# Expert weights moved to the first group, a split moved to GpSimd, and two reorderings at the ends of the matmul chain

## The diff under test

Four parts. The experts' weights are computed in the first group's `front` on DVE, with one reduction and with the reciprocal written to PSUM. The subtraction for `x_lo` of block 0 goes from DVE to POOL, behind the `r_sc` operations of the same group. ACT makes the first two `h_hi` ahead of the copy of the last `y`. In the last unit, which is written out and no longer a loop on PE and DVE, the last two up products stand together; the last two tiles keep `h` in its bank and are not copied to `h_raw` (which takes the reduced angle), and the last tile's `h_lo` is made on DVE. Declarations are left out here.

```diff
         ps_mix = ps[:, 5, Q * HC + Q * QUAD:Q * HC + 2 * Q * QUAD].rearrange("p (q c) -> p q c", c=QUAD)
+        ps_inv = ps[:, 5, Q * HC + 2 * Q * QUAD:Q * HC + 2 * Q * QUAD + N // 128]
...
                 if isinstance(c, int) and c == NC - 1:
+                    pool.wait_ge(x_hi_done, q)
+                    nc.gpsimd.tensor_tensor(x_lo[:, q - 1, 0:TB], x_lo[:, q - 1, 0:TB].bitcast(F32),
+                                            x_hi[:, q - 1, 0:TB].bitcast(F32), ALU.subtract).then_inc(x_ready, 1)
...
             def gated_unit(u, more, first=False):
-                for k in range(TILES):
+                for k in range(TILES if more else TILES - 1):
...
                 split_high(0, 1, i)
+            def relu_high(u, k):
+                t = TILES * u + k
+                act.wait_ge(h_up, t + 1)
+                act.wait_ge(h_down, t + 1)
+                nc.scalar.activation(h_hi[k % HB][:, :], ps[:, k % 2, :], ACT.Relu).then_inc(relu_hi, 1)
+            relu_high(0, 0)
+            relu_high(0, 1)
...
                 for k in range(TILES):
-                    t = TILES * u + k
-                    act.wait_ge(h_up, t + 1)
-                    act.wait_ge(h_down, t + 1)
-                    nc.scalar.activation(h_hi[k % HB][:, :], ps[:, k % 2, :], ACT.Relu).then_inc(relu_hi, 1)
+                    if not (first and k < 2):
+                        relu_high(u, k)
...
                                          bias=round_sb[:, 0:1]).then_inc(turns, 1)
-                    nc.scalar.activation(h_raw[k % HB][:, :], ps[:, k % 2, :], ACT.Copy).then_inc(h_copied, 1)
+                    if more or k < TILES - 2:
+                        nc.scalar.activation(h_raw[k % HB][:, :], ps[:, k % 2, :], ACT.Copy).then_inc(h_copied, 1)
...
                 step(nc.vector.tensor_tensor(pw_dn[:, :, C - 2 * n:C - n], pw_dn[:, :, C - n:C], by, ALU.mult))
-            nc.vector.tensor_copy(dp_sum[:, 4, 0:1], w_sq[:, 0, 0:1]).then_inc(tables, 1)
+            nc.vector.tensor_copy(dp_sum[:, 1, 0:1], w_sq[:, 0, 0:1]).then_inc(tables, 1)
             def expert_weights():
                 dve.wait_ge(dp_in, 16)
-                step(nc.vector.tensor_tensor(dp_sum[:, 0, :], dp_sb[:, 0, :], dp_sb[:, 1, :], ALU.add))
-                step(nc.vector.tensor_tensor(dp_sum[:, 1, :], dp_sum[:, 0, :], dp_sb[:, 2, :], ALU.add))
-                step(nc.vector.tensor_tensor(dp_sum[:, 2, :], dp_sum[:, 1, :], dp_sb[:, 3, :], ALU.add))
-                step(nc.vector.tensor_scalar(dp_sum[:, 0, :], dp_sum[:, 2, :], 1e-9, None, ALU.add))
-                step(nc.vector.reciprocal(dp_sum[:, 1, :], dp_sum[:, 0, :]))
+                step(nc.vector.tensor_reduce(dp_sum[:, 0, :], dp_sb[:, :, :].rearrange("p e i -> p i e"),
+                                             mybir.AxisListType.X, ALU.add))
+                step(nc.vector.tensor_scalar(dp_sum[:, 0, :], dp_sum[:, 0, :], 1e-9, None, ALU.add))
+                step(nc.vector.reciprocal(ps_inv, dp_sum[:, 0, :]))
                 nc.vector.tensor_tensor(p_sb[:, :, :], dp_sb[:, :, :],
-                                        dp_sum[:, 1, :].unsqueeze(1).broadcast_to([128, E, N // 128]),
+                                        ps_inv.unsqueeze(1).broadcast_to([128, E, N // 128]),
...
                                         ALU.mult).then_inc(r_st_done, 1)
-                if split:
-                    split_x(*split)
+                if first:
+                    expert_weights()
...
             dve.wait_ge(consts_in, 16 * 2)
-            front(0, 0)
+            front(0, 0, first=True)
...
                     more = q < Q - 1 or not last
-                    split = (0, q) if last else None
                     if more:
-                        front(c, q + 1, q < Q - 2 or not last, split)
+                        front(c, q + 1, q < Q - 2 or not last)
...
                         new_state(c, q)
-            attention_block(0, False)
-            expert_weights()
-            with dve.Fori(1, NC - 1) as c:
+            with dve.Fori(0, NC - 1) as c:
...
             expert_unit(UNITS1 - 1, False, True)
-            def angle(t, k):
+            def angle(t, k, kept=False):
                 a, h = h_ang[k % HB][:, :], ps[:, k % 2, :]
+                left = h_raw[k % HB][:, :] if kept else h
                 dve.wait_ge(turns, t + 1)
                 nc.vector.tensor_scalar(a, a, -ROUND, None, ALU.add).then_inc(whole, 1)
                 dve.wait_ge(whole, t + 1)
-                dve.wait_ge(h_copied, t + 1)
-                nc.vector.scalar_tensor_tensor(h, a, -TWO_PI_A, h, ALU.mult, ALU.add).then_inc(reduced, 1)
+                if not kept:
+                    dve.wait_ge(h_copied, t + 1)
+                nc.vector.scalar_tensor_tensor(left, a, -TWO_PI_A, h, ALU.mult, ALU.add).then_inc(reduced, 1)
                 dve.wait_ge(reduced, t + 1)
-                nc.vector.scalar_tensor_tensor(a, a, -TWO_PI_B, h, ALU.mult, ALU.add).then_inc(bank_free, 1)
-            def gate(t, k):
+                nc.vector.scalar_tensor_tensor(a, a, -TWO_PI_B, left, ALU.mult, ALU.add).then_inc(bank_free, 1)
+            def gate(t, k, kept=False):
                 dve.wait_ge(cos_done, t + 1)
-                nc.vector.tensor_tensor(h_ang[k % HB][:, :], h_ang[k % HB][:, :], h_raw[k % HB][:, :],
-                                        ALU.mult).then_inc(gated, 1)
+                h = ps[:, k % 2, :] if kept else h_raw[k % HB][:, :]
+                nc.vector.tensor_tensor(h_ang[k % HB][:, :], h_ang[k % HB][:, :], h, ALU.mult).then_inc(gated, 1)
...
                                         ALU.add).then_inc(sums_free, 1)
-            def cos_unit(u, first):
+            def cos_unit(u, first, last=False):
                 for k in range(TILES):
                     t = TILES * (u - UNITS1) + k
-                    angle(t, k)
+                    angle(t, k, last and k >= TILES - 2)
                     if not (first and k == 0):
-                        gate(t - 1, k - 1)
+                        gate(t - 1, k - 1, last and k - 1 >= TILES - 2)
...
             cos_unit(UNITS1, True)
-            with dve.Fori(UNITS1 + 1, UNITS) as u:
+            with dve.Fori(UNITS1 + 1, UNITS - 1) as u:
                 cos_unit(u, False)
-            gate(TILES * UNITS2 - 1, TILES - 1)
+            cos_unit(UNITS - 1, False, last=True)
+            gate(TILES * UNITS2 - 1, TILES - 1, True)
+            dve.wait_ge(gated_hi, TILES * UNITS2)
+            nc.vector.tensor_tensor(h_lo[(TILES - 1) % HB][:, :], h_ang[(TILES - 1) % HB][:, :],
+                                    h_hi[(TILES - 1) % HB][:, :].bitcast(F32), ALU.subtract).then_inc(last_low, 1)
...
             def down_product(t, parity, k, final=False):
-                pe.wait_ge(gated_lo, t + 1)
+                if final:
+                    pe.wait_ge(last_low, 1)
+                else:
+                    pe.wait_ge(gated_lo, t + 1)
...
                             pe.wait_ge(x2_ready, NC * u + blk + 1)
-                    up_product(t, parity, k, blk * TB)
+                    if not (final and k == 2 * FT - 1):
+                        up_product(t, parity, k, blk * TB)
+                    if final and k == 2 * FT - 2:
+                        up_product(t + 1, parity, k + 1, blk * TB)
...
                     down_product(t - LAG, parity, (k - LAG) % (2 * FT))
-            def unit(u, parity, first=False):
+            def unit(u, parity, first=False, last=False):
                 two_blocks(u, parity, 0, True, first)
+                if last:
+                    two_blocks(u, parity, 1, False, False)
+                    two_blocks(u, parity, 2, False, False, final=True)
+                    return
...
                 unit(2 * i + 2, 0)
-            unit(UNITS - 1, 1)
+            unit(UNITS - 1, 1, last=True)
```

More of the change, by code:

```diff
@@ L155, in build @@
         dp_sb = sb("dp_sb", [128, E, N // 128])
-        dp_sum = sb("dp_sum", [128, 5, N // 128])
+        dp_sum = sb("dp_sum", [128, 2, N // 128])
         p_sb = sb("p_sb", [128, E, N // 128])
@@ L246, in build @@
         gated_lo = sem("gated_lo")
+        last_low = sem("last_low")
         final_down = sem("final_down")
@@ L719, in mix_k, with front @@
                         ALU.mult).then_inc(mix_done, 1)
-            def front(c, q, more=True, split=None):
+            def front(c, q, more=True, first=False):
                 c, q = c + q // Q, q % Q
@@ L1053, in down_product, with two_blocks @@
                     last.then_inc(h_down, 1)
-            def two_blocks(u, parity, pair, head, first):
+            def two_blocks(u, parity, pair, head, first, final=False):
                 for k in range(2 * FT):
```

## What the kernel has to compute

```python
for t in range(S):                                   # B, H, S, D = 4, 8, 768, 48
    cur = np.einsum('bhd,bhe->bhde', u[None] * kt, vt)
    y[:, :, t] = np.einsum('bhd,bhde->bhe', rt, state + cur)
    state = w[None, :, :, None] * state + np.einsum('bhd,bhe->bhde', kt, vt)
...
p = domain_probs / (domain_probs.sum(-1, keepdims=True) + 1e-09)   # (3072, 4)
for e in range(E):                                   # w1 (4, 384, 1024), w2 (4, 1024, 384)
    h = np.maximum(x @ w1[e], 0.0)
    out += p[:, e:e + 1] * (h @ w2[e])
...
h = x @ w_in                                         # (384, 2048)
g = h * np.cos(h)
return (g @ w_out).astype(np.float32)
```

## The kernel as it stood

| what | before |
|---|---|
| time, median of 3 | 1376.53 us |
| profiled execution: its time | 1376.45 us |
| profiled execution: its span | 1374.9 us |
| PE busy | 1353.7 us (98%) |
| DVE / ACT / POOL busy | 763.0 / 566.3 / 408.2 us |
| granted TensorE clock, mean | 0.999 of full speed |
| POOL `r_sc`, 128x512, 96 of them (L388) | 1385 ns each |
| POOL subtraction into `w_split`, 72 of them (L407) | 1481 ns each |
| POOL subtraction into `h_lo`, 96 of them (L443) | 1301 ns each |
| up product (L1037), 9 matmuls, in the chain that ended last | 2.04 us |

### One profiled run, no edit

One profiled execution on the slowest core, in us unless ns is written; L12 is line 12 of the kernel. 1 busy time (PEld: TensorE's weight loads), 2 busy tenths in 40 slices (PEclk: granted clock), 3 DMA queues, 4 the chain that ended last, 5 costly groups with the idle time before them and its releaser, 6 DMA issues.

```text
span 1374.9 us, 25694 instructions
## 1 busy us (share of the span) xinstructions
PE 1353.7 (98%) x9558; PEld 1132.6 (82%) x9558; DVE 763.0 (55%) x1115; ACT 566.3 (41%) x1043; POOL 408.2 (30%) x303
## 2 busy tenths in 40 slices
PE   8799989999999999999999999999999999999998
PEld 6799978888888888888888888888888888888886
DVE  7899955533333344333333344344677677776766
ACT  4566653211211112111121111122577777777775
POOL 8799961101101101101001011011264344344333
PEclk9999999999999999999999999999999999999999
DMA  7667730111101101101101101101000000000011
GB/s 278 218 224 258 254 102 8 44 40 39 38 16 39 38 15 38 43 18 38 38 15 38 38 15 38 40 24 55 3 23 23 0 23 23 0 23 0 23 46 69
DMA packets 24119, 79.37 MB, mean 58 GB/s; under 512 B 3984, under 2 KB 4112, under 8 KB 21008
## 3 DMA queue, kind: packets, MB, share of 16 engines
q1 hardware_dynamic: 23936, 78.88, 17.1%
q10 hardware_dynamic: 144, 0.00, 0.0%
HBM read 69.38 MB, written 4.77 MB: 54 GB/s over the span
## 4 chain that ended last, share of the span: by engine, by line
PE 94%; DVE 3%; issue 2%; ACT 1%; DVEq 0%; POOLq 0%; POOL 0%; ACTq 0%
PE ps L1037 43%; PE ps L1047 42%; PE ps L946 3%; PE ps L985 2%; PE ps L1014 1%; PE ps L1006 1%; DVE k_mix L716 1%; PE ps L919 1%; DVE k_sc L690 1%; PE ps L974 1%; PE ps L1027 0%; ACT a_half L516 0%; DVE r_late L706 0%; DVE acc L908 0%; DVE a_half L745 0%
## 5 line engine op out<-in xcount | busy, mean ns | idle before, releaser
L1047 PE MATMUL ps<-h_hi,w_split 128*128 128x512 f32 x1728 | 579.1, 389 | 1.7 <-POOL h_lo L443 1.7
L1037 PE MATMUL ps<-x_hi,w_split 128*128 (+1 forms) x1728 | 578.7, 389 | 1.9 <-DVE h_lo L787 1.9
L787 DVE SCALAR_TENSOR_TENSOR h_lo<-ps,h_hi 128x512 fp32r<-128x512 f32 x192 | 132.8, 692 | 470.3 <-ACT h_hi L579 470.3
L1047 PEld LDWEIGHTS ps<-h_hi,w_split 128*128 128x128 f32 x1728 | 324.3, 188 | 70.4 <-POOL h_lo L443 3.0
L1037 PEld LDWEIGHTS ps<-x_hi,w_split 128*128 128x128 f32 x1728 | 324.3, 188 | 69.7 <-DVE h_lo L787 2.2
L579 ACT ACTIVATE h_hi<-ps 128x512 fp32r<-128x512 f32 x192 | 114.9, 598 | 619.9 <-PE ps L1037 619.9
L1047 PE MATMUL ps<-h_lo,w_split 128*128 128x512 f32 x864 | 336.2, 389 | 0.0
L1037 PE MATMUL ps<-x_lo,w_split 128*128 (+1 forms) x864 | 336.1, 389 | 0.0
L407 POOL TENSOR_TENSOR w_split<-w_raw,w_split 128x512 f32 (+1 forms) x72 | 106.5, 1481 | 689.7 <-ACT w_split L534 689.6
L443 POOL TENSOR_TENSOR h_lo<-h_ang,h_hi 128x512 fp32r<-128x512 f32 x96 | 124.9, 1301 | 251.8 <-ACT h_hi L603 251.8
L1037 PEld LDWEIGHTS ps<-x_lo,w_split 128*128 128x128 f32 x864 | 162.2, 188 | 33.6
(11 more groups left out here) (75 smaller groups left out, 961.3 us busy)
## 6 DMA issues: line engine op xcount, KB each, us to landing
rk<-rk_groups SPq DMA_DIRECT2D x24, 1280.0 KB, 5.6
p_bc<-p_rows SPq DMA_DIRECT2D x48, 256.0 KB, 3.2
w_raw<-w_up SPq DMA_DIRECT2D x12, 768.0 KB, 4.9
w_raw<-w_dn SPq DMA_DIRECT2D x12, 768.0 KB, 5.6
vv<-v_groups SPq DMA_DIRECT2D x24, 256.0 KB, 3.0
out<-acc SPq DMA_DIRECT2D x5, 768.0 KB, 3.8
x_lo<-y_sb SPq DMA_DIRECT2D x36, 96.0 KB, 2.5
x_lo<-y_sb SPq DMA_DIRECT2D x12, 64.0 KB, 2.3
```

What stands on the lines that cost most here:

```text
L787: nc.vector.scalar_tensor_tensor(h_lo[k % HB][:, :], ps[:, k % 2, :], 0.0, h_hi[k % HB][:, :].bitcast(F32), ALU.max, ALU.subtract).then_in ...
L1037: last = nc.tensor.matmul(ps[:, k % 2, :], up(parity, w, i, k % FT), x[:, i, ds(col, TB)], start=i == 0 and n == 0, stop=i == KT - 1 and n ...
L1047: last = nc.tensor.matmul(ps_acc[half][:, m, :], down(parity, w, ft, m), h[k % HB][:, :], start=ft == 0 and n == 0, stop=ft == FT - 1 and ...
```

## Measured

Change in run time: -0.57%.

The changed kernel takes 1368.62 us (median of 4 runs, 1367.2 to 1370.21) against 1376.8 us for the kernel before (median of 4, 1375.64 to 1378.27): a ratio of 0.9943, 95% interval 0.993 to 0.9956. The forecast was 1368.1 us within 1365.0 to 1371.5 us. The profiled execution took 1367.2 us, the quickest of the four, with a span of 1365.6 us.

What follows compares the result with a forecast made beforehand. TensorE, busy 98% of the span, was taken as the bound, so only its holes could be won: 4.4 + 0 + 1.9 + 2.1 = 8.4 us saved, giving 1368.1 us, 8 times in 10 within 1365.0 to 1371.5 us.

Steps and rivals of the forecast that it cites:

- the experts' weights: Behind the first block, they hold VectorE 4.83 us while the next group's scaled k waits; change forecast to save 4.4 us.
- nearly vanish: First group: VectorE idles 1.79 us at 16.56 us, so the fewer, shorter weight operations should cost almost nothing there.
- The split of x: Last block: VectorE's 1.76 us split takes about 1.3 us on GpSimd, which loses what VectorE gains: 0, within 1 us.
- The early h tiles: Third up product waits 1.91 us for h_lo behind the last y; turned order has it ready: 1.9 us saved.
- The end: Last down products: holes go, last up product ends 2.04 us earlier, VectorE's subtraction takes half of GpSimd's 1.30 us: 2.1 us saved.
- the three holes of 2.4 us: Last three down products start 2.67 us apart, each taking 2.04 us, with 1.10 us lost ahead of the first.

## Looking back

### Why the total was right and one part of the sum was not

**What moved the time: the experts' weights.** With this part alone the kernel took 1371.91 us against 1376.91 us, ratio 0.9954 (0.994 to 0.9968), where the whole change took 1368.62 us against 1376.8 us. The forecast was 4.4 us from the 4.83 us in which VectorE was held behind the first block, so that the scaled k of the next group came late; the period of that group went from 11.21 to 6.79 us, 4.42 us. The forecast that the operations would nearly vanish in the first group held as well: they took 1.73 us there and the first values started no later than before (25.66 against 26.15 us).

**Why the old operations were so long.** The forecast did not ask. Timeline of VectorE and of GpSimd in the kernel before:

```profile
56.03 1.22 DVE L671 TENSOR_TENSOR dp_sum<-dp_sum,dp_sb 128x24 f32<-128x24 f32 x1
57.29 1.22 DVE L672 TENSOR_TENSOR dp_sum<-dp_sum,dp_sb 128x24 f32<-128x24 f32 x1
58.54 1.19 DVE L673 TENSOR_SCALAR dp_sum<-dp_sum 128x24 f32<-128x24 f32 x1
```

```profile
54.68 5.02 POOL L388 TENSOR_TENSOR r_sc<-rk,pw_up 128x512 f32<-128x512 f32 x4
```

Three of the old operations on 24 elements a partition took 1.2 us each, and each ended 0.03 to 0.04 us behind one of GpSimd's four multiplications, which follow each other every 1.25 us; the last two, behind the fourth, took 0.30 and 0.26 us. The new ones are held little: with the short form alone at the old place they took 1.14 us in all beside the same multiplications, and the period fell to 7.48 us. So the form alone takes 3.73 us of the 4.42 us out of this period. The move alone takes all of it out (6.83 us), but with the old form in the first group the operations took 6.05 us and put off the first values to 28.69 us, 2.5 us later than before. The times do not rank form and place: the short form alone saved 4.3 us by the medians, the move alone 5.5 us and both together 5.0 us, with intervals that overlap, and why the move alone saved more than its trace shows is open. The Trainium skill, page "SBUF — State Buffer", section "Who interferes with whom", says that a VectorE instruction with two SBUF inputs contends with a GpSimd instruction that reads SBUF, and that one with at most one SBUF input outside the two-port modes does not; the rows agree: at the old place the reduction took 0.33 us and the multiplication with a PSUM input 0.26 us in the middle of GpSimd operations. One operation of the new form can still be held: the addition of a constant (TENSOR_SCALAR) took 0.76 us in the first group of the changed kernel and ended 0.03 us behind a GpSimd operation, against 0.18 us at the old place.

**The clock fell there too, but cost little.** In the kernel before, the granted TensorE clock fell to half (0.50, that is 1.2 of 2.4 GHz) behind the weights. Busy times by stretch (stretch, its length, then PE, PEld, DVE, ACT and POOL busy with counts, then the granted clock, DMA share, GB/s):

```profile
64.00:65.00 1.00, 1.00 (x25) 1.00 (x23) 1.00 (x4) 0.53 (x2) 1.00 (x1) 0.50 0.99 285
```

TensorE had been idle from 60.3 to 61.8 us and partly until 64 us. The 16 matmuls that take 0.64 us elsewhere took 1.07 us there; over the whole period TensorE was busy for 8.85 us and not 6.79 us. But VectorE was later still, without a pause from 62 us on: at 66.68 us TensorE waited 0.19 us for k_mix. Only what came behind that wait counts: from there to the values it took 3.38 us, against 3.09 us in the changed kernel (60.19 to 63.28 us). So by this estimate the clock has some 0.3 us of the 4.42 us, and VectorE the rest.

Elsewhere the clock does bear on the times. In the changed kernel no stretch of the trace shows less than full clock; four of the five traces of kernels with parts of the change show one or two such stretches behind other holes. All 23 runs of the kernel before that were made beside the experiments had a mean clock of 0.999 or less; two of the four runs of the changed kernel had 1.000, and these took 1367.2 and 1367.6 us against 1369.6 and 1370.2 us of the others. At a mean clock of 0.999 the kernel before took 1376.5 us (mean of seven of those runs), 6.6 us more than the mean of these two others; two runs are few.

**The split of x: forecast 0, measured 0.45 us.** Up to the first up product 24.29 us became 23.84 us. The reason held: what VectorE got back, GpSimd took, since it waited 2.84 us for the first rounded x and its scaled r came late; TensorE waited 1.6 us for them in that block, which it did not before. The gain itself is not clear of chance: with the split on VectorE the stretch took 24.27 to 24.29 us in four traces, but 23.13 us in a fifth, in which one split took VectorE 0.68 us and not 1.76 us.

**The early h tiles: forecast 1.9 us, measured 0.11 us.** The forecast turned the order of ScalarE's copy of the last y and the first h_hi, and the step that failed was that h_lo would then be ready when the values end. The third up product still waited 1.82 us for it. It would not have, if the copy of y had been all that stood ahead of h_hi. But the three roundings of the down weights stand there too, and they waited 4.68 us for a load which waits for GpSimd's remainders of the up weights, which the split had pushed back. The forecast saw that these remainders come later and did not follow them to the load. With the h tiles moved ahead of the roundings the third up product came 6.29 us behind the first, not 8.21 us, and with the split back on VectorE 6.32 us. So by this stage either part of the change works without the other, and together one took away what the other gave. The medians of these two kernels (1368.33 and 1368.32 us) do not show it against 1368.62 us; their first passes of the attention loop took 26.5 and 25.7 us where the traced execution of the changed kernel took 24.0 us.

**The end: forecast 2.1 us, measured 1.5 us.** The last up product did end one down product earlier, and the three holes of 2.4 us became one of 1.03 us (three down products of 2.04 us from 1350.65 us on, and the next one at 1357.80 us). What was mis-sized is VectorE's chain: with h kept in its bank, the reduced angle goes to SBUF, and the two operations that read it there took 1.22 and 1.50 us where 0.69 us was usual, both beside a GpSimd subtraction and both ending 0.54 us behind its end. This is read from the trace; no run was made on it, and that GpSimd held them is argued only.

**The sum.** The four parts came to 4.42 + 0.45 + 0.11 + 1.51 = 6.5 us where 8.4 us were forecast, 1.8 us too much for the h tiles and 0.6 us for the end. The two traced executions are 9.3 us apart: 2.8 us more, of which 1.89 us lie in the first pass of the attention loop, 0.49 us ahead of it and 0.43 us in other groups. That pass took 24.0, 25.7 and 26.5 us in three kernels with the same program there, so it is not the change's gain. The interval of the ratio stands for 6.1 to 9.6 us and holds both sums. The main cause and its size were right; that the median came 0.5 us from the forecast was partly luck.

### What to carry to other kernels

When a small operation lasts as long as a neighbour engine's large one, see whether they end together: it may be held by it. Then change its operands (here one reduction for three additions, and an intermediate in PSUM) as well as its place; here either took most of the hole away. When work moves to another engine, follow that engine's queue to the end, through buffers that come free later and loads that start later, and back into the queue of the engine that the next part of the change relies on. Where runs of one kernel spread by more than a part can give, read each part from its own stage, and in more than one trace. A slow engine costs only what comes behind the last wait: matmuls at half clock ahead of a later VectorE were nearly free.

### What was not expected of the hardware

Stalls in the first pass of the attention loop. The second to fourth group, in that pass, hold stalls on TensorE or on VectorE that no event in the profile ends: 1.70, 2.35 and 0.83 us on TensorE in the kernel before; in the changed kernel a VectorE operation of 0.7 us is recorded with 4.42 us. In the seven traces the three groups take 24.0 to 26.6 us, where three later groups take 20.2 us. The places are fixed, though not every trace has every stall: in all seven, the scores of the fourth group stop ahead of the last 27 of their 64 matmuls. The profile also lists 7 to 9 transfers of instructions in each trace between 26 and 56 us, and none between 70 and 160 us, where the loop goes round again. That the engines wait there for their instructions would fit; no run tried it.

The clock does not fall behind every hole. The hole of 1.9 us at the third up product was followed by half clock in the run with the weights alone, and not in the kernel before, where it was as long. From the run with the weights alone (stretches as above):

```profile
192.00:193.00 1.00, 1.00 (x4) 0.81 (x3) 1.00 (x3) 0.11 (x1) 1.00 (x1) 0.50 0.99 170
```

There the time from the third up product to the end was 1178.94 us against 1177.40 us: 1.5 us for this stage, where TensorE is busy without a break behind the hole. The traces of the short form alone and of the move alone show half clock at the same place, and 1178.8 to 1179.0 us.
